# Half of w_in moves behind the expert weights, half of the second-layer weights moves ahead, and the first pair of the large stage is reordered

## The diff under test

- The four w_in blocks become `win_0` to `win_3`. Blocks 0 and 1 are loaded early; blocks 2 and 3 are loaded after `l1_1`, behind the last w2, into the room of the first group's w1, each with a semaphore of its own.
- The first halves (chunks 0 to 3) of w2 of experts 4 and 5 get buffers of their own (`w2_d`, `w2_e`), where two w_in blocks lay, and are loaded where those were. The first of the four w2 parts then has one load in place of three.
- TensorE: the third transposition of `comb` (`parts(2)`) stands in the middle of `l2_1`, the fourth (`parts(3)`, now with other banks) after it; the idle products around them go. The mixing products go block by block of w_in for both halves. In the first pair, `hidden(0, 1, 0)` moves into `plain(0)`, behind its first group.
- VectorE: `copy_comb(3)` moves behind the last slot output, `combine(0, (1,))` ahead of `plain_low_second(0, 0)`. ScalarE: the first `t_high` moves behind the last activations of the first pair.

```diff
         w2_a = at(REG_A, "w2_a", [P, 2 * FEC, D], start=0)
-        win_a = [at(REG_A, "win_a0", [P, FF], start=win_at), at(REG_A, "win_a1", [P, FF])]
+        w2_e = at(REG_A, "w2_e", [P, FEC // 2, D], start=win_at)
+        win_1 = at(REG_A, "win_1", [P, FF])
         h_s = at(REG_A, "h_s", [P, FE])
...
         w2_b = at(REG_B, "w2_b", [P, FEC // 2, D], start=0)
+        win_2 = at(REG_B, "win_2", [P, FF], start=16384)
+        win_3 = at(REG_B, "win_3", [P, FF])
         wo_hi = at(REG_B, "wo_hi", [P, FFC, D], F32R, start=0)
...
         w1_c = at(REG_C, "w1_c", [P, DC, FE])
-        win_c = [at(REG_C, "win_c2", [P, FF]), at(REG_C, "win_c3", [P, FF], start=0)]
+        win_0 = at(REG_C, "win_0", [P, FF])
+        win_s = (win_0, win_1, win_2, win_3)
+        w2_d = at(REG_C, "w2_d", [P, FEC // 2, D], start=0)
         w2_c = at(REG_C, "w2_c", [P, FEC // 2, D], start=8192)
...
         MADE = (1, 3, 2, 4)
+        PARTS_AT = (0, 0, 0, 4)
         W2_PARTS = ((0, 4), (4, 6), (6, 7), (7, 8))
...
                 "l1_0_0", "l1_0_1", "l1_0_2", "l1_0", "ht_0", "l2_0", "parts_0", "st_0",
-                "l1_1_0", "l1_1_1", "l1_1_2", "l1_1", "parts_1", "ht_1", "parts_2", "parts_3", "l2_1", "st_1",
+                "l1_1_0", "l1_1_1", "l1_1_2", "l1_1", "parts_1", "ht_1", "parts_2", "l2_1", "parts_3", "st_1",
                 "mix_0", "mix_1", "m0", "m2", "m1", "m3"]
...
                  "relu_0", "h_t_0", "so_0", "comb_t_0", "so_t_0",
-                 "relu_1", "comb_t_1", "h_t_1", "comb_t_2", "comb_t_3", "so_1", "so_t_1", "mix_gl_0", "mix_gl_1"]
+                 "relu_1", "comb_t_1", "h_t_1", "comb_t_2", "so_1", "so_t_1", "comb_t_3", "mix_gl_0", "mix_gl_1"]
         pe_at = {m: n + 1 for n, m in enumerate(PE_M)}
...
                 return w2_c[:, f0:f1, :] if f1 <= FEC // 2 else w2_b[:, f0 - FEC // 2:f1 - FEC // 2, :]
+            if g == 1 and j < 2 and f1 <= FEC // 2:
+                return (w2_d, w2_e)[j][:, f0:f1, :]
             places = ((w2_s0, w2_pre, w2_a[:, 0:FEC, :], w2_a[:, FEC:2 * FEC, :]),
...
             def load_win(c):
-                sp.dma_start((win_a[c] if c < 2 else win_c[c - 2])[:, :], win_v[:, c, :]).then_inc(win_in, 16)
+                sp.dma_start(win_s[c][:, :], win_v[:, c, :]).then_inc(win_early if c < 2 else win_late[c - 2], 16)
+
+            def load_w2_d():
+                sp.dma_start(w2_d[:, :, :], w2_v[4, :, 0:FEC // 2, :]).then_inc(w2_d_in, 16)
...
                 sp.wait_ge(iotas_all, TILES + 1)
-                load_win(2)
+                load_win(0)
...
                 sp.wait_ge(nat_ready, LAST * STEPS + (SLOT_HALF[1] + 1))
-                load_win(3)
+                load_w2_d()
             sp.wait_ge(pv_done, 2 + BATCH * UNITS - TILES)
...
-            load_win(0)
+            sp.dma_start(w2_e[:, :, :], w2_v[5, :, 0:FEC // 2, :]).then_inc(w2_e_in, 16)
             sp.wait_ge(mid_pe, pe_at["slots_1"])
...
                 load_win(1)
-                load_win(3)
+                load_w2_d()
             sp.dma_start(w2_c[:, :, :], w2_v[7, :, 0:FEC // 2, :]).then_inc(w2_c_in, 16)
...
             for part, (f0, f1) in enumerate(W2_PARTS):
-                for j in range(3):
+                for j in range(2 if part == 0 else 0, 3):
                     sp.dma_start(w2_of(1, j, f0, f1), w2_v[4 + j, :, f0:f1, :]).then_inc(w2_part[part], 16)
...
             sp.wait_ge(mid_pe, pe_at["l1_1"])
+            load_win(2)
+            load_win(3)
             for n in (0, 2, 1, 3):
...
                 pe(f"parts_{b}")
-                own(dve.tensor_copy(comb_t[:, b * SEQ:b * SEQ + 4 * P], bank[0][:, :]), S2)
-                mark(dve.tensor_copy(comb_t[:, b * SEQ + 4 * P:(b + 1) * SEQ], bank[1][:, 0:SEQ - 4 * P]), f"comb_t_{b}")
+                own(dve.tensor_copy(comb_t[:, b * SEQ:b * SEQ + 4 * P], bank[PARTS_AT[b]][:, :]), S2)
+                mark(dve.tensor_copy(comb_t[:, b * SEQ + 4 * P:(b + 1) * SEQ], bank[PARTS_AT[b] + 1][:, 0:SEQ - 4 * P]), f"comb_t_{b}")
...
                     copy_comb(2)
-                    copy_comb(3)
                 pe(f"l2_{g}")
...
+            copy_comb(3)
             for r, times in ((0, 0.0), (2, 1.0), (4, 0.0)):
...
             plain_low(0, 0)
+            combine(0, (1,))
             plain_low_second(0, 0)
             copy_mix(3)
-            combine(0, (1, 3))
+            combine(0, (3,))
             wo_low(0, 1)
...
                     elif n == 7:
-                        act.dma_start(win_c[0][:, :], w_in[2 * P:3 * P, :]).then_inc(win_in, 16)
+                        act.dma_start(win_0[:, :], w_in[0:P, :]).then_inc(win_early, 16)
...
             wo_high(3)
-            t_high(0, (0,))
             plain_high(1, 1)
             plain_high_second(1, 1)
-            t_high(0, (1, 2, 3))
+            t_high(0, (0, 1, 2, 3))
             for u in range(2):
...
                     part = comb_parts[:, b % 2, t, :, :].rearrange("p r s -> p (r s)").bitcast(F32)
-                    last = pe.transpose(bank[t // 4][:, (t % 4) * P:(t % 4 + 1) * P], part, ident[:, :])
+                    last = pe.transpose(bank[PARTS_AT[b] + t // 4][:, (t % 4) * P:(t % 4 + 1) * P], part, ident[:, :])
                 mark(last, f"parts_{b}")
...
-                if g == 1:
-                    parts(2)
-                    idle_products(4, 7)
-                    parts(3)
-                    idle_products(3, 7)
                 for f in range(FEC):
+                    if g == 1 and f == FEC // 2:
+                        parts(2)
                     if f == 0:
...
                             pe.wait_ge(w2_in[j], 16 * (1, 1, 3, 2)[j])
-                        if g == 1 and j == 0 and f == FEC - 1:
-                            idle_products(1, 3)
                         if g == 1 and j == 0 and f in [f0 for f0, _ in W2_PARTS]:
-                            pe.wait_ge(w2_part[[f0 for f0, _ in W2_PARTS].index(f)], 3 * 16)
-                        if g == 1 and j == 0 and f in (0, FEC // 2):
-                            pe.wait_ge(w2_b_in if f else w2_c_in, 16)
+                            pe.wait_ge(w2_part[[f0 for f0, _ in W2_PARTS].index(f)], 3 * 16 if f else 16)
+                        if g == 1 and j == 0 and f == 0:
+                            pe.wait_ge(w2_d_in, 16)
+                            pe.wait_ge(w2_e_in, 16)
+                            pe.wait_ge(w2_c_in, 16)
+                        if g == 1 and j == 0 and f == FEC // 2:
+                            pe.wait_ge(w2_b_in, 16)
                         e = 4 * g + j
...
                 mark(last, f"l2_{g}")
-                if g == 1:
-                    idle_products(3, 3)
-                else:
-                    parts(0)
+                parts(3 if g else 0)
                 dve(f"so_{g}")
...
             dve("so_t_1")
-            pe.wait_ge(win_in, 64)
-            for h in range(2):
-
-                for c in range(DC):
-                    win = win_a[c] if c < DC // 2 else win_c[c - DC // 2]
+            pe.wait_ge(win_early, 32)
+            for c in range(DC):
+                if c >= 2:
+                    pe.wait_ge(win_late[c - 2], 16)
+                for h in range(2):
                     for n in range(4):
                         at_f = (0, CH, HF * P, HF * P + CH)[n] + h * GF * P
-                        last = pe.matmul(bank[2 * h][SLOTS * n:SLOTS * (n + 1), 0:CH], so_t[:, c, :], win[:, at_f:at_f + CH],
-                                         start=(c == 0), stop=(c == DC - 1), tile_position=(0, SLOTS * n))
-                mark(last, f"mix_{h}")
+                        last = pe.matmul(bank[2 * h][SLOTS * n:SLOTS * (n + 1), 0:CH], so_t[:, c, :], win_s[c][:, at_f:at_f + CH],
+                                         start=(c == 0), stop=(c == DC - 1), tile_position=(0, SLOTS * n), skip_group_check=True)
+                    if c == DC - 1:
+                        mark(last, f"mix_{h}")
             def spread_mix(h):
...
                     last.then_inc(product_done, (1, 1, 1, 4)[n])
-                    if c == 0 and n == 1:
-                        pe.wait_ge(mix_dve, 2)
-                        hidden(0, 1, 1, False)
+                    if c == 0 and n < 2:
+                        pe.wait_ge(mix_dve, n + 1)
+                        hidden(0, 1, n, False)
                     if n >= 2:
...
             hidden(0, 0, 1, True)
-            pe.wait_ge(mix_dve, 1)
-            hidden(0, 1, 0, False)
-            idle_products(1, 6)
+            idle_products(2, 6)
             plain(0)
```

More of the change, by code:

```diff
@@ L101, in build @@
         bias0_last = at(REG_A, "bias0_last", [P, 2, P])
-        win_1 = cursor[REG_A]
+        win_at = cursor[REG_A] - 8192
         bias0_first = at(REG_A, "bias0_first", [P, HEADS - 2, P])
@@ L106, in build @@
         w2_at = cursor[REG_A]
-        win_at = win_1 - 8192
         assert win_at >= 32768 and win_at + 16384 + FE * 4 <= w2_at and w2_at + 16384 <= REG_B - REG_A
@@ L260, in build @@
         w2_c_in = sem("w2_c_in")
```

(5 more changed lines are left out.)

## What the kernel has to compute

```python
# attention: 4 batches, 8 heads, 768 rows, head size 64; 8 global and 96 local columns, ALiBi bias
attn = softmax(mask(q @ k.T / 8 - slope * dist)) @ v      # -> x: 3072 x 512
# soft mixture of experts: 8 experts, 4 slots each, F = 1024
logits = x @ phi                                          # 3072 x 32
slot_input = softmax_over_rows(logits).T @ x              # 32 x 512
for e in range(8):
    h = relu(slot_input[e] @ w1[e])                       # 4 x 1024  (first layer)
    slot_out[e] = h @ w2[e]                               # 4 x 512   (second layer)
c = softmax_over_slots(logits)                            # 3072 x 32
x2 = c @ slot_out
# last stage
g = relu(x2 @ w_in) ** 2                                  # w_in 512 x 2048
out = g @ w_out                                           # w_out 2048 x 512
```

## Where the time went without the edit

| what | value |
|---|---|
| median of 3 runs | 505.05 us (504.94 to 505.18) |
| the profiled execution's own time | 504.66 us |
| span of its trace | 502.9 us |
| TensorE (PE) busy | 479.9 us, 95% |
| VectorE (DVE) busy | 363.8 us, 72% |
| ScalarE (ACT) busy | 346.6 us, 69% |
| granted TensorE clock | 1.0 |
| DMA | 77.24 MB, 154 GB/s in the mean |

### One profiled run, no edit

The page is one execution under the profiler, slowest core; times in us unless marked ns, Lnnn a source line. Parts: engine busy times, 40 slices in busy tenths (PEclk is TensorE's granted clock), DMA queues, the critical chain, the costliest instruction groups (busy, mean ns, idle before and its releaser), DMA issues.

```text
span 502.9 us, 12848 instructions
## 1 busy us (share of the span) xinstructions
PE 479.9 (95%) x4604; PEld 398.6 (79%) x4604; DVE 363.8 (72%) x1026; ACT 346.6 (69%) x763; POOL 94.4 (19%) x223
## 2 busy tenths in 40 slices
PE   2999999999999998998899999999999999999996
PEld 1667777677676642426689999999999999999996
DVE  5687877786787571318998978777587777768782
ACT  2788897887888710008999877777777776777740
POOL 1545554554455404400000000000000000000000
PEclk9999999999999999999999999999999999999999
DMA  7699889885565789994001011010110101001011
GB/s 284 256 343 366 343 316 328 322 299 195 175 200 195 296 327 405 417 404 162 1 1 44 2 43 42 0 42 0 42 42 0 42 0 42 28 14 42 0 43 42
DMA packets 17979, 77.24 MB, mean 154 GB/s; under 512 B 2320, under 2 KB 2320, under 8 KB 14352
## 3 DMA queue, kind: packets, MB, share of 16 engines
q1 hardware_dynamic: 14720, 60.95, 32.8%
q10 hardware_dynamic: 3216, 15.73, 8.2%
HBM read 70.39 MB, written 6.29 MB: 152 GB/s over the span
## 4 chain that ended last, share of the span: by engine, by line
PE 76%; ACT 9%; DVE 4%; DMA 3%; issue 3%; SPq 2%; POOL 1%; DVEq 0%; ACTq 0%; POOLq 0%
PE bank L1652 14%; PE bank L1651 14%; PE bank L1653 14%; PE bank L1308 5%; ACT probs L1028 5%; PE bank L1623 4%; PE bank L1296 4%; PE bank L1323 4%; DMA w_a<-w_dram 2%; PE bank L1328 2%; SPq L413 2%; PE bank L1291 2%; PE bank L1369 2%; PE bank L1580 2%; PE bank L1348 2%
## 5 line engine op out<-in xcount | busy, mean ns | idle before, releaser
L1028 ACT ACTIVATE probs<-probs,nmax 128x232 f32<-128x232 f32 (+1 forms) x192 | 88.6, 463 | 31.1 <-DVE nmax L554 30.2
L464 POOL TENSOR_SCALAR probs<-probs,rden 128x232 f32<-128x232 f32 (+1 forms) x192 | 82.5, 448 | 89.0 <-DVE rden L563 89.0
L1651 PE MATMUL bank<-t_hi,s_hi 128*128 128x256 f32 x352 | 98.7, 280 | 0.0
L1652 PE MATMUL bank<-t_lo,s_hi 128*128 128x256 f32 x352 | 98.6, 280 | 0.0
L1653 PE MATMUL bank<-t_hi,s_lo 128*128 128x256 f32 x352 | 98.5, 280 | 0.0
L1151 ACT ACTIVATE g_s<-bank 128x1024 f32<-128x1024 f32 x47 | 47.9, 1022 | 29.2 <-PE bank L1623 29.2
L1199 ACT ACTIVATE s_hi<-s 128x512 fp32r<-128x512 f32 x88 | 55.0, 627 | 18.5 <-DVE s L956 14.7
L1651 PEld LDWEIGHTS bank<-t_hi,s_hi 128*128 128x128 f32 x352 | 66.5, 189 | 0.0
L1652 PEld LDWEIGHTS bank<-t_lo,s_hi 128*128 128x128 f32 x352 | 66.4, 189 | 0.0
L1653 PEld LDWEIGHTS bank<-t_hi,s_lo 128*128 128x128 f32 x352 | 66.4, 189 | 0.0
L879 DVE TENSOR_TENSOR s_lo<-s,s_hi 128x512 fp32r<-128x512 f32 x88 | 56.9, 687 | 6.8 <-DVE s L956 3.5
(11 more groups left out here) (200 smaller groups left out, 1024.2 us busy)
## 6 DMA issues: line engine op xcount, KB each, us to landing
qkv_s<-qkv_dram SPq DMA_DIRECT2D x15, 1028.0 KB, 7.3
qkv_s<-qkv_dram SPq DMA_DIRECT2D x16, 704.0 KB, 5.9
w_s<-w_dram ACTq DMA_DIRECT2D x5, 2048.0 KB, 11.4
w_s<-w_dram SPq DMA_DIRECT2D x13, 512.0 KB, 8.6
out_dram<-o_stage SPq DMA_DIRECT2D x24, 256.0 KB, 2.0
wo_raw<-w_out_dram SPq DMA_DIRECT2D x4, 1024.0 KB, 14.5
w_a<-w_dram SPq DMA_DIRECT2D x3, 1024.0 KB, 11.6
w_a<-w_dram SPq DMA_DIRECT2D x5, 512.0 KB, 7.5
```

The lines of the kernel that those rows point to most:

```text
L464: last = pool.tensor_scalar(probs[:, v % 2, m, a, 0:w], probs[:, v % 2, m, a, 0:w], rden[:, v % 2, m, a:a + 1], 1.0, ALU.mult, ALU.mult)
L1028: act.activation(probs[:, v % 2, m, a, 0:w], probs[:, v % 2, m, a, 0:w], ACT.Exp, bias=nmax[:, v % 2, m, a:a + 1], scale=-1.0, accum_out=d ...
L1651: pe.matmul(OUT[n], hi, W_HI[n](at_f), start=(c == 0 and f == 0 and n in (0, 2, 4, 5)), stop=False, skip_group_check=True)
L1652: pe.matmul(OUT[n], hi, W_LO[n](at_f), start=False, stop=False, skip_group_check=True)
```

## Expected

The prediction took the DMA queue to bound the kernel around the change, then ScalarE up to 249. It summed 1.1 + 0.9 = 2.0 us, 505.05 - 2.0 = 503.05, and predicted 503.1 us, range 502.2 to 504.8.

## Timing with the edit

New time over old: 0.998, so close to no change.

The change takes 503.75 us (median of 22 runs, 502.80 to 505.79) against 504.93 us before (22 runs, 504.05 to 506.12). The ratio is 0.998, with a 95% interval of 0.9972 to 0.9988: 1.2 us faster. The profiled execution took 503.34 us, its span is 501.5 us in place of 502.9.

The account below looks back on a forecast made before the run.

Parts of the forecast that it names:

- The second layer ends 4.5 us earlier, and the products that make the mixing matrix (the mix) end near 225.: Second layer and mix: the last w2 lands 5.2 us earlier, so the layer ends about 4.5 us earlier, mix near 225.
- Most of it is lost behind the copy of the w_out block that lands at 225.6.: ScalarE after the mix: first wo_hi copy still runs 225.65 to 227.56, mix_gh copy behind it can start near 227.6.
- 1.1 us reaches ScalarE's chain.: Spreading products: they can start near 228.4 in place of 229.47, about 1.1 us gained; ScalarE sets the pace from there.
- the way to a slower kernel: TensorE idles about 3.5 us before the spreading products, its clock drops, 2 to 3 us lost: 505.5 us; chance of slower 0.08.
- ScalarE sets the pace up to 249, and VectorE's next part of w_out comes 1.5 us earlier and doesn't hold TensorE back.: Spreading products to 249: ScalarE works almost without pause; VectorE's wo_low(0, 1) comes about 1.5 us earlier, not holding plain(0) back.
- 0.9 us from the t_hi copy.: First pair: moving the first t_hi copy behind the last ReLU takes about 0.9 us off the path to 249.19.
- What reaches 249 counts in full.: After 249: TensorE runs unbroken to the end, so the whole 2.0 us gained by then is kept.

## Looking back

### Why the prediction was right in direction and too large in size

The kernel became 1.2 us faster, where 2.0 was forecast. The gain has two sources. The moved loads end the second layer 4.5 us earlier, but little of that gets through, and this is the main cause of the small result: ScalarE has the first copy of w_out (`wo_hi`) ahead of the copy of the mixing matrix in its program, and w_out lands when it did before. With the order of these two turned round, and nothing else moved but VectorE's part of it, the products that spread the matrix over the partitions start at 226.13 us in place of 228.42, and the kernel is 2.8 us faster than before in place of 1.2. The other source is one copy of a block sum (`t_hi`, 1.04 us) that no longer stands on ScalarE's path to the last ReLU of the first pair. Alone, the loads gave 0.7 us and the reordered first pair 0.8 by the medians.

- **The second layer ends 4.5 us earlier, and the products that make the mixing matrix (the mix) end near 225.** Right: the last products of the layer start at 218.94 in place of 223.48, and the mix is over at 224.99 in place of 229.5.
- **Most of it is lost behind the copy of the w_out block that lands at 225.6.** Right: the block landed at 225.57, and the spreading products started at 228.42, 1.05 us earlier, where 1.1 was forecast. The mix copies run at 227.38, right behind the copy of w_out, with the mix there since 225. The Trainium skill, PSUM — Partial Sum Buffer, Engine vs sequencer instructions, says that ScalarE's queue is strictly first in, first out; the trace agrees.
- **1.1 us reaches ScalarE's chain.** This term was too large. 0.70 us got there (first ReLU half at 230.97 in place of 231.67). TensorE stood empty for 3.43 us, and from about 230 to 233 its granted clock was 0.50; four hidden products (`comb_t` times `mix`, ahead of the ReLU) took 1.12 us in place of 0.74. With that stretch filled with idle products the clock stayed at 1.00 and 0.35 us came back. The prediction had this fall as the way to a slower kernel, at a price of 2 to 3 us. The fall came and the price was far smaller, because ScalarE set the pace there: only the first hidden products counted, and by 234, when the long product groups ran, the clock was back at 1.00.
- **ScalarE sets the pace up to 249, and VectorE's next part of w_out comes 1.5 us earlier and doesn't hold TensorE back.** Right, with 2.0 us in place of 1.5: ScalarE has no wait from 230.97 on until that ReLU, VectorE's second `wo_lo` starts at 237.20 in place of 239.16, and the wait of 0.97 us that TensorE had for VectorE at 242.11 is gone.
- **0.9 us from the t_hi copy.** Right up to 249: with the first pair reordered alone, TensorE's last wait ended 0.93 us sooner after the landing of w_out. At the last product 0.58 us of it was left, and the kernel took 504.24 us against 505.06.
- **What reaches 249 counts in full.** This step failed in part: 0.37 us was lost behind it. The hidden product there starts 1.64 us earlier, the last product of the kernel 1.27 us earlier (497.45 in place of 498.72). TensorE did not run unbroken. Timelines of PE and DVE with the change:

```profile
275.65 0.28 PE L1665 MATMUL bank<-t_hi,s_lo 128*128 128x256 f32 x1
275.87 0.39 PE L1663 MATMUL bank<-t_hi,s_hi 128*128 128x256 f32 x1
```

```profile
275.12 1.30 DVE L894 TENSOR_TENSOR s_lo<-s,s_hi 128x512 fp32r<-128x512 f32 x2
```

  Products there stand 0.12 us apart, and here one starts 0.22 us after the last. The first of two subtractions of VectorE that make `s_lo`, a factor of the next product (1.30 us for both), is over near 275.8. From the hidden products ahead of it to those behind it are 4.99 us (272.41 to 277.40), where it was 4.79 before (274.06 to 278.85), and to the next 6.16 in place of 6.00.

  This loss comes with the reordered first pair. The kernel with the first pair reordered alone has it too (4.97 and 6.16 us), though its hidden products stand where they stood before (274.00), and so has the one with the empty stretch filled. The kernel with the loads alone doesn't (4.79 and 6.00), nor does the one with the mix copied first, which is further ahead (272.08; 4.80 and 5.99). The t_hi copy is moved and not saved: it runs behind the last ReLU of the first pair, in a row with the three others. ScalarE's next copy of ReLU results (`a_hi`) then starts 1.08 us after the hidden products at 256.34, where it was 0.29 before (257.99). ACT with the change, then before:

```profile
257.42 1.06 ACT L1211 ACTIVATE a_hi<-g_s 128x1024 fp32r<-128x1024 f32 x1
```

```profile
258.28 1.06 ACT L1195 ACTIVATE a_hi<-g_s 128x1024 fp32r<-128x1024 f32 x1 [0.20 <-PE bank L1670]
```

  That s_lo starts 2.71 us after its hidden products in the kernel with the change and 2.70 with the first pair alone, and 2.07 to 2.11 us in the kernels without the loss. That the s_lo ends the wait, and that it is late because of the moved copy, is read from these rows, not tried.

Sum as it came out: 1.05 - 0.35 + 0.94 = 1.64 us, less 0.37 behind 249 = 1.27 us, and 1.18 us by the medians, where 2.0 was forecast. By the medians the loads alone and the first pair alone add up to 1.5 us, which agrees with the whole change's 1.2 within what the intervals allow.

### What to carry to other kernels

When loads are moved to end a stage sooner, look for the next instruction in each engine's own program that waits for a load that did not move: here one copy placed ahead of another held back 2.3 us of 4.5. A stretch that becomes empty on TensorE has a price behind it, to be read in the granted clock; here it was 0.35 us while ScalarE set the pace, and 1.28 us at first where TensorE was on the path. A copy taken off the path is still work of its engine: after it was moved, ScalarE ran 0.8 us further behind TensorE, and 0.35 of the 0.93 us gained by it was lost again some 30 us later.

### What I had not expected of the hardware

The clock also fell behind a shorter empty stretch. With the mix copied first, TensorE waited 1.02 us, worked some 2.6 us, waited 2.26 us, and then ran 512-column products 0.43 us apart at a granted clock of 0.50 from 234 to 237; with eight more idle products in that wait they stood 0.23 us apart. The Trainium skill, TensorE: Matmul & The Clock Gate, section What's actually happening, has it that "the default state is throttled, and activity releases the throttle"; the runs agree in that idle products, whose results nobody reads, kept the clock up both times. In the kernel before, a wait of 1.18 us at 234.22 left it at 1.00.

The times of one kernel may spread with it, but this is not shown. The 22 runs of the change had mean granted clocks of 0.989 to 0.999. The seven at 0.993 or less have a median of 504.83 us and the fifteen others 503.68, a boundary that was drawn with the times in view; the run with the lowest mean, 0.989, took 503.38 us. With the stretch filled, five runs at 0.999 or 1.0 lay within 0.35 us of each other, but 23 runs of the kernel before, at 0.993 to 1.0, lay between 504.33 and 507.13, the slowest of them at 1.0. The mean also counts time that costs nothing: in the profiled execution of the change the clock was at 0.50 again from about 499.6, behind the last product at 497.45.
